# Combining the dense layer's first 256 tokens one block earlier on GpSimd, with seven weight pieces split ahead of the first dense block

### Which function is being tuned?

```python
# 1. attention over keys and values averaged in groups of 8
k_p = k.reshape(B, H, S // 8, 8, D).mean(axis=3)      # v_p likewise
attn = softmax(q @ k_p.T / sqrt(D));  x = (attn @ v_p) -> [4608, 512]
# 2. mixture of 8 experts, two for each token
noisy = x @ w_gate + log1p(exp(x @ w_noise)) * noise
top2_w = softmax of the two largest of noisy
out[mask] += top2_w * (relu(x[mask] @ w1[e]) @ w2[e])   # w1 [8,512,1024], w2 [8,1024,512]
# 3. dense layer
h = x @ w_in                                           # w_in [512, 2048]
y = (h - tanh(h)) @ w_out                              # w_out [2048, 512]
```

### What was edited?

`combine_first` no longer waits for the turn of the last expert block. It writes into `xg_b` and `u_sq[1]`, which nothing else uses there, instead of `xg_b` and `xg`, and takes the two halves of the block one after the other. A new `place_first` waits for that turn and copies the result into `xg` by DMA. Both now stand ahead of the scatter of the last but one block, where they stood behind it. The load of `y_first` waits for `MINB_LAST - 2` blocks, with `MINB_LAST` 5 instead of 4, so the number of blocks it waits for is 3 in both. `MINB_LAST` is also the least number of blocks that the last expert runs. Of the 16 pieces of the second dense weight, 7 instead of 5 are split before dense block 0 begins on ScalarE and VectorE.

```diff
-    MINB, MINB_LAST = 3, 4
+    MINB, MINB_LAST = 3, 5
-    MAXB = N * 2 // NB + MINB * E + 1 + AHEAD
+    MAXB = N * 2 // NB + MINB * E + 2 + AHEAD
...
-        SPLIT_FIRST, SPLIT_FROM = 5, 3
+        SPLIT_FIRST, SPLIT_FROM = 7, 3
...
-            sp.wait_ge(y_out, (g0 + MINB_LAST - 1) * 32)
+            sp.wait_ge(y_out, (g0 + MINB_LAST - 2) * 32)
             settle(sp)
             sp.dma_start(y_first, yt_v[:, 0:1, :, :].rearrange("p b m n -> p (b m) n")).then_inc(y_first_in, 16)
...
-            def combine_first(g):
+            def combine_first():
 
                 pool.wait_ge(c_w_in, 32)
                 pool.wait_ge(y_first_in, 16)
+                for m in range(SUB):
+                    for i, to in enumerate((xg_b[:, m, :], u_sq[1][:, 0:DM])):
+                        pool.tensor_scalar(to, y_first[:, m, i * DM:(i + 1) * DM], c_w[i][:, m:m + 1], None, ALU.mult
+                                           ).then_inc(comb_first, 1)
+                    pool.wait_ge(comb_first, 3 * m + 2)
+                    pool.tensor_tensor(xg_b[:, m, :], xg_b[:, m, :], u_sq[1][:, 0:DM], ALU.add).then_inc(comb_first, 1)
+                    pool.wait_ge(comb_first, 3 * m + 3)
+
+            def place_first(g):
+
                 pool.wait_ge(t_done, g)
                 settle(pool)
                 for m in range(SUB):
-                    for i, to in enumerate((xg_b, xg)):
-                        pool.tensor_scalar(to[:, m, :], y_first[:, m, i * DM:(i + 1) * DM], c_w[i][:, m:m + 1], None, ALU.mult
-                                           ).then_inc(comb_first, 1)
-                for m in range(SUB):
-                    pool.wait_ge(comb_first, 2 * m + 2)
-                    pool.tensor_tensor(xg_b[:, m, :], xg_b[:, m, :], xg[:, m, :], ALU.add).then_inc(first_ready, 1)
-                for m in range(SUB):
-                    pool.wait_ge(first_ready, m + 1)
                     pool.dma_start(xg[:, m, :], xg_b[:, m, :]).then_inc(x_in, 16)
 
             most, g0, col = most_blocks(E - 1)
+            combine_first()
+            place_first(g0 + most + 2)
             last_rows(g0 + most, col + most * SUB, False)
-            combine_first(g0 + most + 2)
             last_rows(g0 + most + 1, col + most * SUB + SUB, True)
```

More of the change, by code:

```diff
@@ L235, in attention_moe_ffn @@
         c_w_in, y_in, comb, comb1 = sem("c_w_in"), sem("y_in"), sem("comb"), sem("comb1")
-        y_first_in, comb_first, first_ready = sem("y_first_in"), sem("comb_first"), sem("first_ready")
+        y_first_in, comb_first = sem("y_first_in"), sem("comb_first")
         sq_ready, poly_ready, inner_ready = sem("sq_ready"), sem("poly_ready"), sem("inner_ready")
```

### Where does the old version spend its time?

How to read it: one execution, slowest core, us unless ns; L and a number is a source line. 1 busy time by engine, 2 the same in 40 slices (tenths; PEclk the granted TensorE clock), 3 DMA queues, 4 the chain that set the end, 5 groups by cost and what they waited for, 6 DMA issues and landing times.

```text
span 1958.1 us, 35480 instructions
## 1 busy us (share of the span) xinstructions
PE 1898.7 (97%) x13064; PEld 1725.6 (88%) x13065; DVE 996.8 (51%) x1920; ACT 818.8 (42%) x1719; POOL 518.0 (26%) x507
## 2 busy tenths in 40 slices
PE   7999889999999999999999989999999999999999
PEld 6888778898999999999989978999999999999998
DVE  4888733313213131321313157766666777777665
ACT  5888613323223231322323245444444444444444
POOL 2155442221222111222112142222223222222222
PEclk9999889999999999999999999999999999999999
DMA  9788524322213131221314121000011000000000
GB/s 235 180 180 175 133 59 140 123 72 88 91 46 139 43 129 43 94 88 48 134 43 138 58 72 55 32 32 32 32 49 48 32 32 32 32 32 32 32 32 22
DMA packets 94360, 152.22 MB, mean 78 GB/s; under 512 B 18912, under 2 KB 62048, under 8 KB 91488
## 3 DMA queue, kind: packets, MB, share of 16 engines
q1 hardware_dynamic: 70304, 100.24, 16.4%
q0 software_dynamic: 24000, 51.26, 9.6%
HBM read 110.54 MB, written 40.40 MB: 77 GB/s over the span
## 4 chain that ended last, share of the span: by engine, by line
PE 86%; DVE 4%; issue 4%; DMA 3%; POOL 2%; ACT 1%; ACTq 0%; DVEq 0%; SPq 0%; POOLq 0%; another core or an unknown queue 0%
PE banks L841 14%; PE banks L840 14%; PE banks L839 14%; PE banks L830 13%; PE banks L832 13%; PE banks L831 13%; PE banks L820 3%; DMA slot_row<-row_w,slot_w 2%; POOL slot_row L540 1%; PE banks L728 1%; PE banks L705 1%; DVE mx L1242 0%; DVE x_sb L1252 0%; POOL k_raw L501 0%; DVE w_lo L1398 0%
## 5 line engine op out<-in xcount | busy, mean ns | idle before, releaser
L830 PE MATMUL banks<-x_hi,w_hi 128*128 128x256 f32 x2304 | 639.0, 277 | 7.0 <-DVE x_lo L1417 4.0
L832 PE MATMUL banks<-x_hi,w_lo 128*128 128x256 f32 x2304 | 638.6, 277 | 4.1 <-issue 4.1
L831 PE MATMUL banks<-x_lo,w_hi 128*128 128x256 f32 x2304 | 638.7, 277 | 2.6 <-issue 2.6
L839 PE MATMUL banks<-w_hi,h_hi 128*128 128x512 f32 x1184 | 468.9, 396 | 5.5 <-DVE h_lo L1499 3.0
L841 PE MATMUL banks<-w_hi,h_lo 128*128 128x512 f32 x1184 | 467.2, 395 | 0.0
L840 PE MATMUL banks<-w_lo,h_hi 128*128 128x512 f32 x1184 | 464.4, 392 | 0.0
L830 PEld LDWEIGHTS banks<-x_hi,w_hi 128*128 128x128 f32 x2304 | 434.8, 189 | 10.3 <-DVE x_lo L1417 4.7
L831 PEld LDWEIGHTS banks<-x_lo,w_hi 128*128 128x128 f32 x2304 | 434.8, 189 | 5.7 <-issue 3.2
L832 PEld LDWEIGHTS banks<-x_hi,w_lo 128*128 128x128 f32 x2304 | 434.8, 189 | 4.7 <-issue 4.7
L668 POOL TENSOR_SCALAR large<-u_sq 128x512 uint8<-128x512 f32 x144 | 222.5, 1545 | 569.0 <-ACT u_sq L1150 302.4
L1424 DVE SCALAR_TENSOR_TENSOR h_lo<-banks,h_hi 128x512 fp32r<-128x512 f32 x144 | 99.6, 692 | 377.1 <-ACT h_hi L1079 196.0
(11 more groups left out here) (166 smaller groups left out, 2047.0 us busy)
## 6 DMA issues: line engine op xcount, KB each, us to landing
w_raw<-in_moe_w SPq DMA_DIRECT2D x32, 1024.0 KB
y<-y_rows SPq DMA_DIRECT2D x17, 1024.0 KB, 5.2
q_sb<-in_q SPq DMA_DIRECT2D x32, 288.0 KB
x_rows<-x_sb SPq DMA_DIRECT2D x32, 288.0 KB
out_x<-y_sb SPq DMA_DIRECT2D x36, 256.0 KB, 2.1
k_raw<-in_k SPq DMA_DIRECT2D x16, 288.0 KB
v_raw<-in_v SPq DMA_DIRECT2D x16, 288.0 KB
w_raw<-in_moe_w_in SPq DMA_DIRECT2D x4, 1024.0 KB
```

The source lines that it names most:

```text
L830: pe.matmul(part, hi, x_hi[:, c, :], start=(c == 0), stop=False)
L831: pe.matmul(part, hi, x_lo[:, c, :], start=False, stop=False)
L832: mm = pe.matmul(part, lo, x_hi[:, c, :], start=False, stop=(c == NC - 1))
L839: pe.matmul(p_y[m][:, :], hi, w_hi[par][:, o:o + DM], start=(j == 0), stop=False)
```

### How long did it take before?

| what | value |
|---|---|
| time, median of 3 runs | 1941.0 us (1938.81 to 1941.1) |
| the profiled execution's own time | 1959.74 us |
| its span | 1958.1 us |
| busy TensorE / VectorE / ScalarE / GpSimd | 1898.7 / 996.8 / 818.8 / 518.0 us |
| share of TensorE in the chain that ended last | 86% |
| blocks of the last expert in the trace | 5: four whole ones and a half one |
| TensorE's turn of dense block 0 / of dense block 1 starts at | 1140.60 / 1191.85 us |

### What was expected?

TensorE bounds the kernel except where experts pass into the dense layer; 6.8 us of wait and about 1.7 us of clock gained, perhaps 1.65 us lost, net most likely 8.2 us, so 1932.8 us, range 1930.5 to 1936.5.

### Did it help?

New time over old: 0.9951, so close to no change.

The kernel with the change takes 1933.17 us (median of 13 runs, 1928.29 to 1937.35), the kernel before 1941.76 us (13 runs, 1938.81 to 1948.39). The ratio is 0.9951, with a 95% interval of 0.994 to 0.9962: 9.5 us less by the ratio (7.4 to 11.7), 8.6 us by the medians. The profiled execution's own time is 1934.03 us, its span 1932.3 us.

What follows compares the result with a forecast made beforehand.

Steps and rivals of the forecast that it cites:

- When the combined tokens are ready: Ahead of dense block 0: load lands 4.8 us after issue, about 9 us of arithmetic, copy lands long before the turn.
- The scatter behind it: On GpSimd after the moved combining: the last but one block's scatter, not ready before 1124, is not held up.
- The wait, 6.8 us: Ahead of the turn of dense block 0: TensorE's idle time goes, minus 6.8 us.
- The clock, 1.7 us: Behind the turn of dense block 0: the granted clock of 0.62 over 4.4 us goes, about 1.7 us more gained.
- Seven pieces in front: VectorE in dense block 0: work only reordered; TensorE waits for block 1's combining instead of piece 9; no size given.
- the low clock behind the turn of dense block 1: Behind that turn on TensorE: a dip like 0.67 over 5 us may now come, costing 1.65 us.
- The end of the combining: On VectorE, the end of combining block 1, at 1191.15 before, moves earlier by 8.6 us.
- The rival of an added block: Last expert: a fifth block without rows would cost about 23 us, some 1956 us; chance of slower 0.02.

### Why was the prediction right, and where it was off?

**The main cause.** The kernel is faster because TensorE no longer waits 6.83 us for the first combined tokens of the dense layer, and no longer works at a low granted clock behind that wait. The whole change took 1933.17 us against 1941.76 us. In a second series, where the kernel before took 1943.24 us, it took 1930.86 us with the combining moved and only five pieces split in front; with a wait of 5.0 us put back by useless work on GpSimd, it took 1941.94 us and the gain was gone.

**When the combined tokens are ready.** The prediction took a landing 4.8 us after the load is issued, then about 9 us of arithmetic, and a copy that lands long before the turn. The load took 4.7 us, the arithmetic ran from 1093.05 to 1102.15, which is 9.1 us, the copy landed by 1106.7, and TensorE turned the block at 1116.56. (This trace runs 17.2 us ahead of that of the kernel before, so the 1119.5 of the prediction is 1102.3 in it.) The scatter behind it wasn't held up: it still began when ScalarE had the results, at 1106.78. The margin is so wide that a kernel with the copy put back behind the scatter, 8.7 us later, still had no wait at this turn and took 1934.77 us. So the arithmetic's place mattered, not the copy's.

**The wait, 6.8 us.** It went in full: from the turn of the last whole expert block to that of dense block 0 there are 16.98 us instead of 23.81.

**The clock, 1.7 us.** Before, the granted clock was 0.62 over the 4.4 us behind the wait; after, it was 1.00. ScalarE's copy of the last expert rows, which frees it for the dense layer, came 3.73 us after the turn (1120.29) instead of 5.53 us (1146.13), so 1.80 us were regained and 8.63 us in all. The prediction had about 8.6, though its terms, 6.8 and 1.7, add up to 8.5. The Trainium skill, "TensorE: Matmul & The Clock Gate", section "Part 1: The HAM clock gate", names two states of the array, 1.2 GHz when it has been idle and 2.4 GHz when it has been busy. The trace agrees: with the 5.0 us wait put back the granted clock was 0.50 over 4.4 us, which is 1.2 GHz. The 0.62 is then a mean over both levels.

**Seven pieces in front.** The prediction said that VectorE's work is only reordered, and that TensorE would wait for the combining of block 1 in place of piece 9. Both runs that took the change apart bear this out: seven pieces alone took 1942.98 us, a ratio of 0.9998, and the five-piece kernel with the combining moved, at a ratio of 0.9939, was no slower than the whole change at 0.9951. TensorE's wait of 2.5 us on a piece became one of 2.3 to 2.5 us on the combining of block 1.

**The step that was off** is the last one, the low clock behind the turn of dense block 1, worth 1.65 us with a "may". In the profiled run of the change it didn't come: the granted clock stayed at 1.00. In the other three kernels that had this wait (seven pieces alone, the copy put back, the wait put back) it was 0.66 to 0.68 over the 5 us behind it, and the block took 46.35 to 46.44 us. Each kernel was profiled once, so whether the change's other runs had it isn't known. With the change the block still took 1.05 us longer than before (45.70 us instead of 44.65), mostly because its matmuls stood further apart, 138 in 16 us where the run with seven pieces alone had 143 in the same place at the same recorded clock. That spacing had begun about 23 us ahead of the turn, so the wait there isn't its cause. The cause is open.

Two sizes were off as well. The end of the combining moved by 9.01 us rather than 8.6. And the turn of dense block 1 moved by 9.57 us, since it came 0.14 us behind that end instead of 0.70 us. Less the 1.05 us, this makes the 8.52 us of the trace. The forecast was 8.2 us, which the prediction doesn't add up from its terms, and the measured medians differ by 8.6 us: right in size, while the small terms behind the main one were off in opposite directions and partly cancelled.

**The rival of an added block** (the least number of blocks for the last expert raised from 4 to 5) had no effect on these inputs, where the last expert has five blocks already: TensorE makes 464 transposes for turns in either trace, eight for a block, so 58 blocks before and after. By the code, an expert that needs four would run one more; this wasn't tried.

### What carries over to other kernels?

When the busiest engine waits at a seam between two phases, look at what the helper that ends the wait did before: here, in the kernel before, GpSimd had stood idle from 1105.93 to 1123.93, though its inputs had landed by about 1110, and 9 us of arithmetic placed behind a scatter instead of ahead of it cost 8.5 us. Price such a wait by its length and by the slow matmuls behind it, and keep the slack in view: all that the copy needed was to be there in time, and a place 8.7 us later did as well. Doing pieces of a helper's work earlier, where the helper is full up to the next hand-over, moved the wait to that hand-over and gained nothing here (a ratio of 0.9998).

### What did the runs show of the hardware?

The time lost to the low clock behind a wait didn't grow with the wait. Behind 6.83 us of idle TensorE the clock was 0.62 over 4.4 us (1.7 us lost), behind 5.0 us it was 0.50 and then 0.93 (2.55 us lost). The longer wait had more of the low clock inside it, where TensorE had no work to slow down: 0.65 against 0.82 over the 5 us ahead of the turn. With 0.35 x 5.0 and 0.18 x 5.0 us added for those stretches, both come to about 3.4 us. Behind waits of only 2.5 us the clock was 0.66 to 0.68 over 5 us in five of six profiled runs (1.6 to 1.7 us lost). The sixth, with 2.30 us, kept the full clock.

GpSimd's multiplication of a 128x512 tile by a column takes 1.57 us where VectorE's takes 0.48 us, and its addition of two such tiles 1.30 us, where VectorE's two-input operations take 0.69 us. The Trainium skill, "GPSIMD Engine Reference", section "4.1 Engine selection", puts two-input operations on GpSimd at about twice VectorE's time, and one-input ones at about line rate. The trace agrees on the first (1.9 times) and not on the second (3.3 times); what decides is the measurement.
